# Attention, expert layer and feed-forward in one kernel: smaller portions of early routing, and half of the first expert's weights loaded behind the chunks

### What does this kernel compute?

```python
def _attn_ref(q, k, v):                      # (4, 8, 768, 64)
    for t in range(S):
        state = gamma * state + einsum('bhd,bhe->bhde', k[:, :, t], v[:, :, t])
        y[:, :, t] = scale * einsum('bhd,bhde->bhe', q[:, :, t], state)

def _moe_ref(x, modality_id, w_gate, modality_bias, w1, w2):   # 3072 tokens, 512 wide, 8 experts
    logits = x @ w_gate + modality_bias[modality_id]
    e_idx = np.argmax(logits, axis=1)
    gate_w = softmax(logits)[np.arange(N), e_idx]
    for e in range(E):
        mask = e_idx == e
        h = np.maximum(x[mask] @ w1[e], 0.0)
        out[mask] = gate_w[mask, None] * (h @ w2[e])

def _moe2_ref(x, w_in, w_out):               # hidden 2048
    h = x @ w_in
    return (h * (1.0 / (1.0 + np.exp(-1.702 * h)))) @ w_out
```

### Which lines change?

- Of the first expert, pieces 0 to 3 are loaded at chunks 15 to 18 (before: 13 to 16) and pieces 4 to 7 behind the loads of the last chunk (before: at 19 to 22). Splits 0 to 3 come at chunks 17 to 20 and split 4 at 22, on ScalarE and VectorE; pieces 5 to 7 are split on GpSimd, behind its chunk work.
- The gather of the early rows is issued at chunk 22 (before: 16).
- The routing portions on VectorE are cut smaller and spread over chunks 7 to 16; the bias is made in two portions.
- In the last chunk of each batch only the values are loaded, since the state isn't updated there.
- In chunk 0 the tensor engine does the outputs and the scores of chunk 1 before the state update, and VectorE the mask of chunk 1 before the copy of the state. Sync and GpSimd wait for this first state update before they use its buffers again.

```diff
-EARLY_LOAD_AT = 13
-EARLY_PIECES_AT = {EARLY_LOAD_AT: (0,), 14: (1,), 15: (2,), 16: (3,), 19: (4,), 20: (5,), 21: (6,), 22: (7,)}
-EARLY_SPLIT_AT = {14: 0, 15: 1, 16: 2, 17: 3, 19: 4, 20: 5, 22: 6, 23: 7}
-EARLY_GATHER_AT = 16
+EARLY_LOAD_AT = 15
+EARLY_PIECES_AT = {15: (0,), 16: (1,), 17: (2,), 18: (3,), TILES - 1: (4, 5, 6, 7)}
+EARLY_SPLIT_AT = {17: 0, 18: 1, 19: 2, 20: 3, 22: 4}
+COUNT_AT, CHOOSE_AT, PLACE_AT, LIST_AT, ORDER_AT = EARLY + 1, EARLY + 2, EARLY + 5, EARLY + 8, EARLY + 9
+EARLY_GATHER_AT = TILES - 2
...
             def load_kv(t):
                 i = t % IN_BUFS
-                sp.dma_start(kv_in[:, i, :, :], kv[t]).then_inc(kv_landed[i], DMA_INC)
+                if t % CHUNKS < CHUNKS - 1:
+                    sp.dma_start(kv_in[:, i, :, :], kv[t]).then_inc(kv_landed[i], DMA_INC)
+                else:
+                    sp.dma_start(kv_in[:, i, 1, :], kv[t, :, 1, :]).then_inc(kv_landed[i], DMA_INC)
...
+            pool.wait_ge(w_ready, len(EARLY_SPLIT_AT))
+            for i in range(len(EARLY_SPLIT_AT), EXPERT_PIECES):
+                hi, lo = (W[:, slot_at(0) + at_:slot_at(0) + at_ + PIECE] for at_ in piece_places(i))
+                pool.wait_ge(raw_in[i % RAW_BUFS], DMA_INC * (i // RAW_BUFS + 1))
+                nc.gpsimd.tensor_copy(hi, raw[:, i % RAW_BUFS, :]).then_inc(hi_copied, 1)
+                pool.wait_ge(hi_copied, i - len(EARLY_SPLIT_AT) + 1)
+                nc.gpsimd.tensor_tensor(lo, raw[:, i % RAW_BUFS, :], hi.bitcast(F32), ALU.subtract).then_inc(w_ready, 1)
...
             for t in range(TILES):
                 if t % TRIPLE == 1 and t > 1:
                     add_parts(t // TRIPLE - 1)
-                if t == 0:
-                    copy_state(t)
                 if t + 1 < TILES:
                     mask(t + 1)
...
-                if t % CHUNKS < CHUNKS - 1 and t > 0:
+                if t % CHUNKS < CHUNKS - 1:
                     copy_state(t)
                 if t == SETTLE_AT + 1:
                     prepare_bias()
+                    bias_of(0)
+                if t == SETTLE_AT + 2:
+                    bias_of(1)
+                if t == COUNT_AT:
+                    rate_early()
+                    count_early()
+                if t == CHOOSE_AT:
+                    choose_early()
+                if t == CHOOSE_AT + 1:
+                    name_early()
+                if t == CHOOSE_AT + 2:
+                    rank_early()
+                if t == PLACE_AT:
+                    place_early()
+                if t == PLACE_AT + 1:
+                    tiles_early()
+                if t == PLACE_AT + 2:
+                    lanes_early()
+                if t == LIST_AT:
+                    list_early()
+                if t == ORDER_AT:
+                    order_early()
+                if t == ORDER_AT + 1:
+                    size_early()
+                    take_early()
                 if t in EARLY_SPLIT_AT:
                     first_lo(EARLY_SPLIT_AT[t])
-                if t == EARLY + 1:
-                    count_early()
-                if t == EARLY + 2:
-                    choose_early()
-                if t == EARLY + 3:
-                    rank_early()
-                if t == EARLY + 4:
-                    order_early()
-                if t == EARLY + 5:
-                    place_early()
-                if t == EARLY + 6:
-                    lanes_early()
-                if t == EARLY + 8:
-                    list_early()
...
+                if t == 0:
+                    outputs(t)
+                    scores(1)
                 if t % CHUNKS < CHUNKS - 1:
                     update_state(t)
-                outputs(t)
-                if t == 0:
-                    scores(1)
+                if t > 0:
+                    outputs(t)
```

More of the change, by code:

```diff
@@ L156 @@
 swapped = lambda pair: pair % 2 == 1
-EARLY_LOAD_AT = 13
-EARLY_PIECES_AT = {EARLY_LOAD_AT: (0,), 14: (1,), 15: (2,), 16: (3,), 19: (4,), 20: (5,), 21: (6,), 22: (7,)}
-EARLY_SPLIT_AT = {14: 0, 15: 1, 16: 2, 17: 3, 19: 4, 20: 5, 22: 6, 23: 7}
-assert len(EARLY_SPLIT_AT) == EXPERT_PIECES
-EARLY_GATHER_AT = 16
+EARLY_LOAD_AT = 15
[3 more added lines that the diff above has]
+EARLY_GATHER_AT = TILES - 2
 EARLY_MARK = 8
@@ L583, in _ @@
                 sp.wait_ge(xT_done, t - IN_BUFS + 1)
+                if t == IN_BUFS:
+                    sp.wait_ge(state_done, 1)
                 load_qk(t)
@@ L653, in scale @@
                 wait(pool, xT_done, max(t - KS_BUFS + 1, 0))
+                if t == KS_BUFS:
+                    pool.wait_ge(state_done, 1)
                 if c < CHUNKS - 1:
@@ L720, in split_pieces @@
                     nc.gpsimd.tensor_copy(hi, raw[:, i % RAW_BUFS, :]).then_inc(hi_copied, 1)
-                    pool.wait_ge(hi_copied, EXPERT_PIECES * rank + i + 1)
+                    pool.wait_ge(hi_copied, EXPERT_PIECES * rank + (EXPERT_PIECES - len(EARLY_SPLIT_AT)) + i + 1)
                     nc.gpsimd.tensor_tensor(lo, raw[:, i % RAW_BUFS, :], hi.bitcast(F32), ALU.subtract).then_inc(w_ready, 1)
@@ L1279, in hidden_lo, with rate_early @@
                     tt(hT_lo[:, part, :], ps_hT[s], hT_hi[:, part, :].bitcast(F32), ALU.subtract).then_inc(hT_split, 1)
-            def count_early():
+            def rate_early():
                 dve.wait_ge(logits_added, EARLY // TRIPLE)
+                dve.wait_ge(tables_in, DMA_INC)
                 step(red(e_top[:, :], logits[:, 0:EARLY, :], AX_X, ALU.max))
@@ L1287, in count_early @@
                                                     c_("expert").unsqueeze(1).to_broadcast([P, EARLY, NE]), ALU.mult, ALU.add))
+            def count_early():
                 step(red(e_arg[:, :], e_val[:, :, :], AX_X, ALU.min))
@@ L1300, in choose_early, with name_early @@
                 step(tt(e_is[:, :], e_key[:, :], e_one[:, 2:3].to_broadcast([P, NE]), ALU.is_equal))
+            def name_early():
                 step(red(e_one[:, 0:1], e_count[:, :], AX_X, ALU.max))
@@ L1323, in order_early, with size_early @@
                 step(tt(e_up_to[:, :, :], e_up_to[:, :, :], e_earlier[:, :, :], ALU.add))
+            def size_early():
                 step(ts(e_earlier_slots[:, :, :], e_earlier[:, :, :], float(P), None, ALU.mult))
@@ L1337, in place_early, with tiles_early @@
                                                     ALU.mult, ALU.add))
+            def tiles_early():
                 step(nc.vector.tensor_copy(e_at_i[:, :], e_at[:, :]))
@@ L1349, in lanes_early, with take_early @@
                     early_hot_ready, 1)
-                tt(e_lane_hot[:, :, :], e_lane_i[:, :].unsqueeze(2).to_broadcast([P, EARLY, P]),
-                   c_("lane").unsqueeze(1).to_broadcast([P, EARLY, P]), ALU.is_equal).then_inc(early_hot_ready, 1)
+                for i in range(0, EARLY, EARLY // 2):
+                    tiles = slice(i, i + EARLY // 2)
+                    tt(e_lane_hot[:, tiles, :], e_lane_i[:, tiles].unsqueeze(2).to_broadcast([P, EARLY // 2, P]),
+                       c_("lane").unsqueeze(1).to_broadcast([P, EARLY // 2, P]), ALU.is_equal).then_inc(early_hot_ready, 1)
+            def take_early():
                 step(tt(e_take[:, :, :], e_is[:, :].unsqueeze(2).to_broadcast([P, NE, EARLY]),
@@ L1366, in prepare_bias, with bias_of @@
                 step(nc.vector.tensor_copy(mod_f[:, :], mod_i[:, :, 0]))
[L1367 to L1372, removed]
+            def bias_of(m):
+                step(ts(r_top[:, :], mod_f[:, :], float(m), None, ALU.is_equal))
+                dst = bias if m == 0 else r_diff
+                step(tt(dst[:, :, :], over_e(r_top[:, :]), over_t(bias_rows[:, m, :]), ALU.mult))
+                if m == NMOD - 1:
+                    step(tt(bias[:, :, :], bias[:, :, :], r_diff[:, :, :], ALU.add))
             for t in range(TILES):
@@ L1902, in parts @@
                 wait(pe, logits_summed, n)
-                if n == EARLY // TRIPLE:
+                if n == CHOOSE_AT // TRIPLE:
                     pe.wait_ge(early_count_read, 1)
-                if n == EARLY // TRIPLE + 1:
+                if n == PLACE_AT // TRIPLE:
                     pe.wait_ge(early_pos_read, 1)
-                if n == EARLY // TRIPLE + 2:
+                if n == LIST_AT // TRIPLE:
                     pe.wait_ge(early_token_ready, 1)
@@ L1937, in _ @@
                     parts(t // TRIPLE - 1)
+                if t == 0:
+                    outputs(t)
+                    scores(1)
                 if t % CHUNKS < CHUNKS - 1:
                     update_state(t)
-                outputs(t)
-                if t == 0:
-                    scores(1)
-                if t == EARLY + 2:
+                if t > 0:
+                    outputs(t)
+                if t == CHOOSE_AT:
                     pe.wait_ge(early_counted, 1)
+                    pe.wait_ge(logits_summed, t // TRIPLE)
                     mm(ps_e_count, c_("ones"), e_count[:, :], start=True, stop=True).then_inc(early_count_done, 1)
```

(8 more changed lines are left out.)

### What did one profiled run look like?

How to read it: one execution, slowest core, us unless ns; L and a number is a source line. 1 busy time by engine, 2 the same in 40 slices (tenths; PEclk the granted TensorE clock), 3 DMA queues, 4 the chain that set the end, 5 groups by cost and what they waited for, 6 DMA issues and landing times.

```text
span 929.0 us, 18549 instructions
## 1 busy us (share of the span) xinstructions
PE 907.9 (98%) x6709; PEld 787.9 (85%) x6710; DVE 542.6 (58%) x860; ACT 393.9 (42%) x645; POOL 217.1 (23%) x231
## 2 busy tenths in 40 slices
PE   7988999999999999999999999999999999999998
PEld 5767787888888888887888899988889998889997
DVE  3687684555555552232655788645588854467663
ACT  1324523444444442232554654334555434454432
POOL 4535237723114823200120000232000021000003
PEclk7999999999999999999999999999999999999999
DMA  9999676997777876212475665687565567566653
GB/s 338 338 356 390 227 188 210 318 352 265 268 244 250 325 258 215 57 35 70 148 241 192 190 185 184 207 287 230 178 210 184 185 211 228 187 198 211 187 183 137
DMA packets 97216, 205.98 MB, mean 222 GB/s; under 512 B 7676, under 2 KB 50852, under 8 KB 97140
## 3 DMA queue, kind: packets, MB, share of 16 engines
q1 hardware_dynamic: 71056, 129.54, 43.0%
q10 hardware_dynamic: 19188, 55.64, 16.6%
q0 software_dynamic: 6896, 19.77, 6.9%
HBM read 149.04 MB, written 55.88 MB: 221 GB/s over the span
## 4 chain that ended last, share of the span: by engine, by line
PE 92%; DVE 4%; issue 1%; DMA 1%; POOL 0%; ACT 0%; SPq 0%; POOLq 0%; DVEq 0%
PE bank L1965 27%; PE bank L1967 27%; PE bank L1966 26%; PE bank L2004 2%; PE bank L1876 2%; PE bank L1847 2%; PE bank L1829 1%; PE bank L2082 1%; PE bank L1885 1%; PE bank L1896 1%; DVE masked L1242 1%; PE bank L1863 1%; DMA kv_in<-kv 1%; PE bank L1910 1%; DVE lane_hot L1488 0%
## 5 line engine op out<-in xcount | busy, mean ns | idle before, releaser
L1965 PE MATMUL bank<-ring,act_hi 128*128 128x256 f32 x672 | 190.5, 283 | 0.0
L1966 PE MATMUL bank<-ring,act_hi 128*128 128x256 f32 x672 | 190.2, 283 | 0.0
L1967 PE MATMUL bank<-ring,act_lo 128*128 128x256 f32 x672 | 190.2, 283 | 0.0
L858 ACT ACTIVATE act_hi<-act_f 128x1024 fp32r<-128x1024 f32 x84 | 88.9, 1058 | 117.6 <-PE bank L1967 117.6
L1965 PE MATMUL bank<-mix_hi,ring 128*128 128x512 f32 x336 | 131.5, 391 | 0.0
L1967 PE MATMUL bank<-mix_hi,ring 128*128 128x512 f32 x336 | 130.8, 389 | 0.0
L1966 PE MATMUL bank<-mix_lo,ring 128*128 128x512 f32 x336 | 130.7, 389 | 0.0
L1965 PEld LDWEIGHTS bank<-ring,act_hi 128*128 128x128 f32 x672 | 129.0, 192 | 0.5
L1683 DVE TENSOR_TENSOR act_lo<-act_f,act_hi 128x1024 fp32r<-128x1024 f32 x84 | 102.6, 1222 | 45.4 <-ACT act_hi L858 45.1
L1966 PEld LDWEIGHTS bank<-ring,act_hi 128*128 128x128 f32 x672 | 129.0, 192 | 0.1
L1967 PEld LDWEIGHTS bank<-ring,act_lo 128*128 128x128 f32 x672 | 129.0, 192 | 0.0
(11 more groups left out here) (246 smaller groups left out, 1513.0 us busy)
## 6 DMA issues: line engine op xcount, KB each, us to landing
ring<-w_parts SPq DMA_DIRECT2D x84, 512.0 KB, 4.5
ring<-w_parts SPq DMA_DIRECT2D x24, 1024.0 KB, 5.9
ring<-w_parts SPq DMA_DIRECT2D x24, 768.0 KB, 4.8
w_parts<-part_hi ACTq DMA_DIRECT2D x16, 896.0 KB
qk_in<-qk SPq DMA_DIRECT2D x24, 512.0 KB, 6.5
kv_in<-kv SPq DMA_DIRECT2D x24, 512.0 KB, 8.0
raw<-w SPq DMA_DIRECT2D x24, 512.0 KB, 7.1
mix_in<-w_quads ACTq DMA_DIRECT2D x16, 512.0 KB, 5.1
```

The lines of the kernel that those rows point to most:

```text
L858: copy = lambda dst, src: nc.scalar.activation(dst, src, ACT.Copy)
L1965: mm(dst, hi, w_hi, start=first, stop=False, skip_group_check=skip)
L1966: mm(dst, hi, w_lo, start=False, stop=False, skip_group_check=skip)
L1967: return mm(dst, lo, w_hi, start=False, stop=last, skip_group_check=skip)
```

### How long did it take before?

| | |
|---|---|
| time, median of 3 runs | 933.14 us (929.92 to 934.80) |
| the profiled execution's own time | 930.76 us |
| its span | 929.0 us |
| tensor engine busy (PE) | 907.9 us, 98% |
| VectorE busy (DVE) | 542.6 us, 58% |
| ScalarE busy (ACT) | 393.9 us, 42% |
| GpSimd busy (POOL) | 217.1 us, 23% |
| engines on the chain that ended last | PE 92%, DVE 4%, issue 1%, DMA 1% |

### What was expected?

The tensor engine limits the attention chunks, at 21 matmuls per us. Gains of 3, 2.0 and 0.3 us sum to 5.3; less 0.8 us, 933.1 - 4.5 = 928.6 us; stated 928.5, 8 in 10 between 924.5 and 932.5.

### Faster or slower?

New time over old: 0.9965, so close to no change.

The changed kernel takes 927.99 us (median of 21 runs, 926.2 to 933.0), the kernel before 931.29 us (21 runs beside it, 929.05 to 935.32). The ratio is 0.9965, with a 95% interval of 0.9954 to 0.9976: 3.3 us faster. The profiled execution took 927.52 us, its span is 925.7 us.

The account below looks back on a forecast made before the run.

Parts of the forecast that it names:

- the two large ones: In the attention chunks: 3 us from smaller routing portions at 60 to 80 us, 2.0 us from the start.
- The order of chunk 0: 2.0 us forecast: At the start, first outputs no longer stand behind k_scaled (1.04 us) and the state update (1.12 us): 2.0 us.
- The routing portions: 3 us forecast: At 60 to 80 us, smaller VectorE portions make masks wait less; with moved weight pieces, 3 of 3.9 us back.
- not on the path: Three GpSimd splits, 10.3 us, are done by about 120 us, before their first read at about 134 us.
- its 0.8 us: Cost charged for the first rows' gather, moved to chunk 22 and sharing transfer engines with four pieces, and for chunk 22.
- The later loads: Half of the weight pieces leave the crowded stretch for 100 to 110 us, where the DMA share is 0.30.
- The feared late gather: Gather queues behind 2 MB of pieces, tensor engine stands about 7 us, about 935 us; slower by over 0.5%: 0.07.
- the shift reaches the end whole: Behind the chunks the tensor engine is full, so the whole shift should reach the end: 933.1 - 4.5 = 928.6 us.

Follow-up runs that it names:

- the four parts: Each alone on the kernel before: order of chunk 0, ratio 0.999; smaller VectorE portions, 1.0003; later loads, gather and GpSimd splits, 1.0016; key rows left out, 0.9998.

### Why was the prediction nearly right?

The prediction said 928.5 us, 4.5 us below the 933.1 us of its base, for a likely range of 924.5 to 932.5 us. Measured were 927.99 us, and 3.3 us below a kernel before that took 931.29 us beside it. The direction was right. That the time itself came within 0.6 us has luck in it: the base, a median of three runs, was 1.8 us too high, and the gain was 1.2 us smaller than forecast. Of the sum's terms the two large ones held, but don't stand alone as the sum takes them, and one was missing: what the splits on GpSimd cost.

**The main cause of the gain** is that the tensor engine stands less in the chunks, at two places at once. With the old order of chunk 0 put back into the changed kernel it was 2.9 us slower (ratio 0.9996 for 0.9965). With the old, larger VectorE portions put back it was 3.1 to 3.4 us slower (1.0001). In both cases the intervals of the ratios don't overlap. Neither showed much by itself: the order alone gave 0.9 us (0.999), the portions alone nothing (1.0003), and both intervals hold 1.

**The order of chunk 0: 2.0 us forecast.** The mechanism was right: the wait for the scaled keys went, and the first outputs start at 9.06 us, when the values land. The size was right too. In traces with the full clock from 8 to 20 us the order brings the tensor engine 1.7 to 2.5 us forward; of the 2.9 us measured in the finished kernel up to 1.2 us can be the granted clock, whose mean was 0.9960 with the old order and 0.9973 with the new one.

**The routing portions: 3 us forecast.** Right in size, 3.1 to 3.4 us in the finished kernel, and in place: the matmuls at 60 to 80 us rose from 339 to 399. What the prediction didn't say is that this holds only together with the other parts. Alone, the portions filled that hole (408) and opened one at 80 to 100 us (331 matmuls for 410), because portions moved to chunks 15 and 16 landed on the splits of weight pieces there, and the granted clock fell to 0.50 behind that hole. With the later loads the splits come later.

**Terms that aren't additive.** The sum added the terms as if each stood alone. Taken alone, the four parts gave -0.9, +0.3, +1.5 and -0.2 us, together +0.7 us, each known to about 1.2 to 1.5 us; the whole gave -3.3 us. Order and portions alone together gave 1.7 us (0.9982); without the 1 MB of key rows 3.3 us (0.9964); with half of the expert's weights loaded behind the last chunk's loads as well, and their splits out of the way, 6.1 us (0.9934). The intervals of the first two overlap, that of the last is clear of both. The share of the transfer engines stands near 1.0 from 10 to 100 us. An estimate from rows: the 1 MB of key rows and the 2.1 MB of weights are 3.1 MB, and at 400 GB/s, as the windows show, that is 7.8 us of transfers. That the transfers are the second limit, which the engines reach once they stop waiting for each other, fits this series and the estimate; it is argued and not shown, since the last step also takes splits from VectorE.

**The cost: "not on the path".** This is the step that failed. The prediction priced the three splits on GpSimd at 10.3 us, right (10.4 us in the trace), put the first need of their result at about 134 us, and charged nothing for them; its 0.8 us were for the gather and for chunk 22. The need comes sooner, at 123.19 us, when the first down projection reads these weights; but the last split was done at 112.63 us, and nobody waits for it. The splits cost time through another engine, which they never signal. While GpSimd splits, VectorE operations of 0.18, 0.36 and 0.35 us took 1.60, 0.73 and 2.55 us, in the routing chain that the tensor engine waits for. They grew by 4.0 us, the chain had 2.5 us to spare, and the tensor engine stood for 1.5 us. The stretch behind the chunks grew from 37.02 to 39.27 us, so 2.25 us went back. Letting GpSimd start its splits earlier, with nothing else changed, returned the operations to their short times and that stretch to 37.03 us, and the time fell by another 2.9 us (924.62 us, ratio 0.9934). Holding the splits back instead, behind the running counts, gave the first operations back their short times and stretched three others, later in the chain, from 1.0 us together to 5.7 us. The tensor engine then waited 4.2 us for VectorE, and the time rose by 4.7 us (931.85 us), to which a lower mean granted clock (0.9943 for 0.9973) adds its part.

**The later loads** were credited with moving half of the pieces from the crowded stretch to the one at 100 to 110 us. They don't go there: they are issued from 86.9 to 94.3 us, and the share of the transfer engines is 0.98 at 95 to 100 us and 0.34 at 100 to 105 us. What changed is that no chunk load stands behind a late piece any more. The last chunk load is issued at 86.36 us, for 93.92 us before (the lead from the start and from the portions is in these 7.6 us too). There are 448 matmuls at 80 to 100 us for 410 before, but in the kernel as changed this is all given back: with the old loads, gather and splits put back it took 927.07 us, no more than the changed kernel's 927.13 us beside it. A gain of this part appears only when the splits are moved off the chain.

**The feared late gather** didn't come about. It was issued from 93.0 to 96.1 us, and the tensor engine has no wait for gathered rows at 104.26 us, where it first reads them. That the shift reaches the end whole was not so in these traces: 7.3 us of lead at the end of the chunks, a part of it the clock's, were 5.05 us at 143 us and 3.3 us at the end, 1.3 us of the later loss in one wait near 614 us whose cause is open.

### What carries over to other kernels?

When work is moved to an idle engine, ask not only when its result is needed but which small operations of a neighbour run beside it: under a 2.4 us subtraction on GpSimd, VectorE operations of 0.2 to 0.4 us lasted up to 2.55 us. Place such work where VectorE reads from PSUM or has slack (one changed wait was worth 2.9 us), and look at the length of single small operations, not at busy shares. Where parts of a change act on the same stretch, test each both alone and by leaving it out of the whole: alone, neither the order (0.9 us) nor the portions (nothing) showed the 3 us that leaving it out cost. And look at the granted clock of a stretch before its length is put down to the change.

### What did the runs show of the hardware?

**VectorE and GpSimd.** VectorE operations with two inputs in SBUF last until a GpSimd operation that runs already has ended: 0.18 to 1.60 us and 0.35 to 2.55 us under subtractions of 2.38 and 2.39 us. A scalar operation on 128x8 elements with a single tensor input was hit as well (0.17 to 2.38 us, under a subtraction of 2.47 us). Masks that read one operand from PSUM weren't (1.29 us for two, with and without GpSimd), nor were reductions (0.35 us under a cast, 0.21 us under a subtraction). GpSimd waits in its turn when VectorE is first: 2.40 to 3.21 us. The same was there in the early routing all along: in the changed kernel an operation on 64 elements takes 0.95 us beside GpSimd's key scaling and 0.22 us right after it:

```profile
75.40 0.95 DVE L1344 TENSOR_TENSOR e_up_to<-consts 128x64 f32<-128x64 f32 x1
76.38 0.22 DVE L1345 TENSOR_TENSOR e_up_to<-e_up_to,e_earlier 128x64 f32<-128x64 f32 x1
```

The Trainium skill has this rule on its page SBUF — State Buffer, section Who interferes with whom: "A DVE instruction with two SBUF inputs contends with a GpSimd instruction that reads SBUF", the shared ports are an exclusive lock, the order of issue decides who waits, and copies, casts and tensor_scalar can contend too, in modes that use two ports. By that rule, masks with an operand in PSUM and reductions should be left alone and the additions hit; the traces agree, with the numbers above.

**The granted clock differs between executions of one program.** In the profiled execution of the kernel before it was 0.51 at 10 to 20 us (nearly all of it the lower level, 1.2 GHz), in that of the changed kernel 0.83, and in a second one of the changed kernel 1.00, after the same wait for the first transfers. Later falls to 0.50 stand behind a hole in the tensor engine's work in some traces: at 88 to 94 us with the portions alone, at 126 to 132 us behind the 4.2 us wait with the splits held back. In a fall at 132 to 136 us a 128x512 matmul lasted 0.63 us instead of 0.39 us, and the stretch behind the chunks 38.37 us, for 37.0 us at the full clock. Of the 21 executions of the changed kernel, the six with a mean granted clock of 0.995 or less took 930.7 us in the median, the other fifteen 927.6 us. So a part of the 7.3 us between the two traces at the end of the chunks is the clock, and only the medians of many runs say what the change is worth.
